# Gathering tokens one tile ahead instead of two, behind the scatter, in a top-2 expert layer

### What does this kernel compute?

```python
def _moe2_ref(x, w_gate, w_noise, noise, w1, w2):
    N, D = x.shape                       # 3072, 384
    E = w_gate.shape[1]                  # 8
    logits = x @ w_gate
    noisy_logits = logits + np.log1p(np.exp(x @ w_noise)) * noise
    top2 = np.argpartition(-noisy_logits, 2, axis=1)[:, :2]
    top2_l = np.take_along_axis(noisy_logits, top2, axis=1)
    top2_w = np.exp(top2_l - top2_l.max(-1, keepdims=True))
    top2_w /= top2_w.sum(-1, keepdims=True) + 1e-09
    out = np.zeros((N, D), dtype=np.float32)
    for e in range(E):
        for k in range(2):
            mask = top2[:, k] == e
            if not mask.any():
                continue
            h = np.maximum(x[mask] @ w1[e], 0.0)     # w1[e]: 384 x 1024
            out[mask] += top2_w[mask, k, None] * (h @ w2[e])
    return out
```

### What was edited?

On GpSimd's queue the gathers of a tile are issued one tile ahead instead of two, each behind the scatters of the tile before: the order gather(t+2), scatter(t) becomes gather(t+1), scatter(t). The first two gathers keep their place. The functions `fetch` and `scatter` themselves, and all other engines, are as before.

```diff
             split_part(2 * E + 1, 1, 1)
-            fetch(1, 1, 0)
-            with pool.Fori(0, (TILES - 2) // 2) as pair:
+            with pool.Fori(0, TILES // 2) as pair:
                 for p in range(2):
-                    fetch(2 * pair + p + 2, p, pair + 1)
+                    fetch(2 * pair + p + 1, 1 - p, pair + p)
                     scatter(2 * pair + p, p, pair)
-            fetch(TILES - 1, (TILES - 1) % 2, (TILES - 1) // 2)
-            for tile in range(TILES - 3, TILES):
-                scatter(tile, tile % 2, tile // 2)
+            scatter(TILES - 1, (TILES - 1) % 2, (TILES - 1) // 2)
```

### What does the profiler show before the change?

The page is one execution under the profiler, slowest core; times in us unless marked ns, Lnnn a source line. Parts: engine busy times, 40 slices in busy tenths (PEclk is TensorE's granted clock), DMA queues, the critical chain, the costliest instruction groups (busy, mean ns, idle before and its releaser), DMA issues.

```text
span 2523.5 us, 40444 instructions
## 1 busy us (share of the span) xinstructions
PE 2426.4 (96%) x14404; PEld 2412.0 (96%) x14404; DVE 1042.4 (41%) x2039; ACT 648.6 (26%) x1165; POOL 502.8 (20%) x327
## 2 busy tenths in 40 slices
PE   6989999999999999999999999999957999999997
PEld 6989999999999999999999999999957999999997
DVE  8992354333333333333333333333553444444443
ACT  3441111111111111111111111112433444444442
POOL 2112101011010110110101101101343333333332
PEclk9999999999999999999999999999978999999999
DMA  5452000000000000000000000001314556555653
GB/s 137 111 149 86 0 25 25 0 25 0 25 25 0 25 25 0 25 0 25 25 0 25 25 0 25 0 25 44 38 19 138 173 153 190 147 172 165 168 173 53
DMA packets 45907, 155.54 MB, mean 62 GB/s; under 512 B 12992, under 2 KB 32320, under 8 KB 37936
## 3 DMA queue, kind: packets, MB, share of 16 engines
q1 hardware_dynamic: 29984, 127.89, 16.1%
q0 software_dynamic: 15888, 27.19, 6.1%
HBM read 130.23 MB, written 24.82 MB: 61 GB/s over the span
## 4 chain that ended last, share of the span: by engine, by line
PE 90%; DVE 6%; issue 2%; DMA 1%; ACT 1%; POOL 0%; DVEq 0%; ACTq 0%; SPq 0%; POOLq 0%
PE bank L1085 43%; PE bank L1076 43%; DVE inv L651 1%; DVE decay L645 1%; PE bank L1190 1%; DVE probs L659 1%; PE bank L994 1%; PE bank L1132 0%; DMA slots<-record,places 0%; DVE state L683 0%; PE bank L1126 0%; DVE stsum L682 0%; ACT xrow L528 0%; DVE x_lo L665 0%; DVE acc L786 0%
## 5 line engine op out<-in xcount | busy, mean ns | idle before, releaser
L1085 PE MATMUL bank<-w_hi,h_hi 128*128 128x384 f32 x2088 | 709.9, 340 | 4.1 <-DVE h_lo L747 4.1
L1085 PE MATMUL bank<-w_hi,h_lo 128*128 128x384 f32 x2088 | 700.1, 335 | 0.0
L1085 PE MATMUL bank<-w_lo,h_hi 128*128 128x384 f32 x2088 | 700.1, 335 | 0.0
L516 ACT ACTIVATE h_hi<-bank 128x384 fp32r<-128x384 f32 x512 | 251.6, 491 | 1338.2 <-PE bank L1076 1337.0
L1076 PE MATMUL bank<-x_hi,w_hi 128*128 (+1 forms) x1536 | 522.1, 340 | 0.0
L1076 PE MATMUL bank<-x_lo,w_hi 128*128 (+1 forms) x1536 | 520.5, 339 | 0.0
L1076 PE MATMUL bank<-x_hi,w_lo 128*128 (+1 forms) x1536 | 520.4, 339 | 0.0
L747 DVE SCALAR_TENSOR_TENSOR h_lo<-bank,h_hi 128x384 fp32r<-128x384 f32 x512 | 284.2, 557 | 391.4 <-ACT h_hi L516 374.9
L758 DVE SCALAR_TENSOR_TENSOR acc<-bank,route,acc 128x384 f32 (+1 forms) x336 | 186.7, 611 | 589.8 <-PE bank L1085 589.8
L1085 PEld LDWEIGHTS bank<-w_hi,h_hi 128*128 128x128 f32 x2088 | 392.5, 188 | 4.6 <-issue 4.6
L1085 PEld LDWEIGHTS bank<-w_lo,h_hi 128*128 128x128 f32 x2088 | 393.0, 188 | 0.0
(11 more groups left out here) (154 smaller groups left out, 1909.4 us busy)
## 6 DMA issues: line engine op xcount, KB each, us to landing
raw<-wts SPq DMA_DIRECT2D x62, 1536.0 KB, 6.4
qka_sb<-qka SPq DMA_DIRECT2D x48, 288.0 KB, 4.8
out_dram<-zrow SPq DMA_DIRECT2D x1, 5376.0 KB, 18.0
v_sb<-v SPq DMA_DIRECT2D x24, 192.0 KB, 2.5
x<-acc SPq DMA_DIRECT2D x8, 576.0 KB
xg<-x,slot_in POOLq DMA_INDIRECT x69, 5.1
out_dram<-ys,slot_out POOLq DMA_INDIRECT x69, 4.6
x<-zrow SPq DMA_DIRECT2D x1, 768.0 KB, 18.7
```

The costliest lines, as they stand in the source:

```text
L516: act.activation(h_hi[:, f], ps_h[f][:, 0:TW], ACT.Relu).then_inc(s_hh, 1)
L1085: mm = pe.matmul(ps_o[s][:, 0:DM], hx, w, start=(first and n == 0), stop=(last and n == 2))
```

### How fast was the old version?

| | before |
|---|---|
| time, median of 3 | 2525.64 us (2525.23 to 2525.72) |
| profiled execution: time / span | 2525.23 / 2523.5 us |
| TensorE busy | 2426.4 us, 96% of the span |
| VectorE / ScalarE / GpSimd busy | 1042.4 / 648.6 / 502.8 us |
| chain that ended last | TensorE 90%, VectorE 6% |
| gathers `xg<-x,slot_in` | x69, 5.1 us from issue to landing |
| scatters `out_dram<-ys,slot_out` | x69, 4.6 us from issue to landing |

### What was predicted before the run?

TensorE was taken as the limit in the sparse stage. Late gathers, including 0.3 us for slower issue, cost 2.0 us in each of 21 steps, 42 us, giving 2567 us, between 2546 and 2587.

### Did it help?

New time over old: 1.0233, so slower.

The changed kernel takes 2582.14 us (median of four, 2577.24 to 2586.68) against 2525.68 us before (2525.23 to 2526.60): the ratio is 1.0233, 95% interval 1.0218 to 1.0249. It is 56.5 us slower. The profiled execution took 2577.24 us with a span of 2575.4 us, the fastest of the four; its span is 51.9 us longer than that of before. TensorE's busy time is 16.5 us longer (2442.9 against 2426.4 us). On record are 15 executions of the changed kernel in all, from 2577.24 to 2589.79 us with a median of 2585.41 us, so the four behind the ratio, and the profiled one above all, are on the short side.

What follows compares the result with a forecast made beforehand.

Steps and rivals of the forecast that it cites:

- TensorE is the limit, nothing waits for the scatter, so nothing is gained: Sparse stage: TensorE is busy all 26.0 us of a step and nothing waited for the scatter, so no gain.
- The gather of tile t+1 now waits for the landing of the scatter of tile t-1: Sparse-stage steps: tokens land at 2243.0, wanted at 2241.3; with slower issue, TensorE stands 2.0 us in 21 steps, 42 us.
- The terms of that sum: Chain within one step: gathers start about 2235.3, last issued 2.6 us later, landing 5.1 us after that, plus 0.3 us.
- The slower issue, put at 0.3 us: GpSimd's gather issue beside VectorE's weight splits: estimated 0.3 us slower, added to each step's chain.
- A weight load was also under way before, so the landing stays as it was: Gather landing beside a weight load: the old median of 5.1 us, from 4.4 to 6.0 us, was kept.
- the stall's price is only its length: TensorE in the sparse stage: each step was charged only its 2.0 us standstill, 42 us over 21 steps.
- The way to the other side: Sparse-stage scatter and gather land about 2 us sooner in sum; time stays 2525.6 us; chance of the same 0.05.

### Why was the prediction right, and what it missed?

- *TensorE is the limit, nothing waits for the scatter, so nothing is gained.* Right. The scatter starts 2.4 us after ScalarE's first result write in both kernels, and no step became shorter.

- *The gather of tile t+1 now waits for the landing of the scatter of tile t-1, arrives after TensorE wants it, and costs 2.0 us in each of 21 steps, 42 us.* Right, and this is the main cause of the 56.5 us: the tokens are turned 20.4 instead of 18.4 us after the result write, TensorE waited for the gathers in 21 steps, and without the stretches of half clock a step is 2.0 us longer, 42 us in all. With the wait for landing moved behind the gather issues alone, the kernel took 2538.3 us, 12.5 us above before. With the weight load moved behind the gathers alone, it took 2553.3 us, 27.5 us above. With both moved, it took 2524.0 us, the time of before (2524.4). The order scatter, gather costs nothing by itself; the wait between them, and the load that the same landing sets off beside the gathers, do. The two shares can't be added up, for each edit alone shortens the same stall.

- *The terms of that sum.* Their total was better than its parts. The gathers were forecast to start 12.3 us after the result write; they start at 13.1 us, about 1 us after the loading queue has acted on the same landing. The last issue was put 2.6 us later, which is what it took. From there, 5.1 us to landing plus 0.3 us were forecast, and 4.7 us were measured to the turn. The errors of +0.8 and -0.7 us cancel, and that is luck. The 5.1 us were the median of all three gathers of a tile, but the last is the one that counts, and it lands 4.6 us after its issue before the change and 4.8 us after it (medians).

- *The slower issue, put at 0.3 us.* The third gather's issue takes 1.44 to 2.22 us, where it took 0.95 before the change. In one step VectorE's split of the weights (with two operands in SBUF) runs from 2206.82 for 1.75 us, and the issue that begins at 2207.95 ends at 2209.39, 0.82 us after the split. It is so in all 21 steps, and in the 21 of the run with the weight load alone moved: the third issue begins inside a split and ends 0.81 to 0.83 us after it, whatever its length. The second gather's issue, which begins ahead of that split and overlaps it, takes its usual 0.98 us. With no weight load beside it, the third gather lands 4.0 us after its issue begins where the issue is long, and 3.2 us where it is not (medians of the runs with the weight load alone moved and with both moved), so by this estimate the long issue costs about 0.8 us. The Trainium skill, SBUF — State Buffer, section "SBUF: two separate sides", says that VectorE instructions with two SBUF inputs and GpSimd instructions that read SBUF share a pair of ports, one blocking the other for its whole length. The gather's list of rows lies in SBUF. The traces agree: an issue that begins inside a split outlasts it, and in the two runs whose gathers start 9.4 us after the result write, clear of the splits, every third issue takes 0.94 to 0.96 us.

- *A weight load was also under way before, so the landing stays as it was.* True as a comparison (5.1 us before, 5.4 after, both medians), but it hid a lever: without the load beside it a gather lands in 3.1 us. The load is issued by the very landing for which the gathers wait, so the two always meet. The Trainium skill, DMA: Bandwidth & Descriptors, section "Queues, rings and completion order", has each transfer engine take turns between the queues with work, a packet at a time. A gather beside a 1.5 MB load would be slower by that rule; the 3.1 and 5.4 us here agree.

- *The step that was missed: the stall's price is only its length.* The time came out 15 us above the forecast of 2567 us, inside the range up to 2587 us but near its end; 4 of the 15 executions on record lie above it. Behind some stalls, the granted clock fell to 1.2 GHz for 3.41 us: five times in the profiled execution, about 1.7 us each. Across the timed executions the longer ones have the lower mean clock (span 2575.5 us at 0.980, 2584.9 us at 0.976). By these rounded clocks the second lost about 10 us more to half clock, an estimate that makes about six more such stretches, and it is 9.4 us longer; only the first was profiled. With ten surplus matmuls ahead of each stall, in time that TensorE would have waited, the clock stayed at full and the time fell to 2573.0 us, though TensorE did more work and the tokens came no sooner. With the stalls cut to about 1.1 us the clock stayed at full too. What decides behind which of the longer stalls it falls was not found: the five lasted 1.8 to 2.3 us, but stalls of up to 2.0 us stayed without it. The run with surplus matmuls was also 4 us above the 2569 us forecast for it, which stays unexplained.

- *The way to the other side: scatter and gather land 2 us sooner in sum without a late gather in flight, and nothing is lost.* It didn't come about. The list load that the scatter's landing releases went out 12.0 us after the result write instead of 11.9, and a gather took 5.4 instead of 5.1 us.

### What carries over to other kernels?

Where one queue both stores results and fetches inputs, put a wait for the store's landing behind the next fetch's issue (here this alone gave back 44 of the 56 us), or issue the fetch first; a chain of store, landing, fetch, landing must otherwise fit between the result and the moment of need, here 20.4 us in 18.4. Look at what else the landing releases: a large load set off at the same moment made the small gather 2.3 us slower. A repeated stall of TensorE can cost more than its length, and the granted clock of the stretches behind it shows by how much.

### What did the runs show of the hardware?

- TensorE's granted clock fell from 2.4 to 1.2 GHz behind stalls of 1.5 to 2.3 us between stretches of full work, 5 times in 21, each time for 3.41 us; behind stalls of about 1.1 us, none of 21.
- When a 1.5 MB load is issued about 0.6 us behind the third of three indirect gathers, this one lands 5.5 to 7.5 us after its issue and the two ahead of it 3.2 to 4.2 us; with no such load beside them, gathers take 3.0 to 4.3 us.
- An indirect gather whose issue on GpSimd begins while VectorE runs a two-operand instruction of 1.75 us on SBUF ends its issue 0.81 to 0.83 us after that instruction, in 42 cases of 42; the issue takes 1.44 to 2.23 us instead of 0.95.
- Ten extra matmuls per step made the kernel faster, 2573.0 instead of 2582.1 us, by keeping the clock up.
